# Four weight-block sums of a Strassen-like product, issued on VectorE in place of GpSimd

## The edit

The function `sums` leaves GpSimd's program and enters VectorE's, with the same four operations on the same blocks, 128 x 256 elements each. `sums(0)` is issued in chunk 4 of the last tile of the first block, and `sums(n + 1)` between `O_lower(n)` and `W_lower(n + 1)`.

```diff
--- before.py
+++ after.py
@@ -491,16 +491,6 @@
                                         win_part(win_hi, 'first').bitcast(F32),
                                         ALU.subtract).then_inc(win_first_ready, 1)
 
-            def sums(n):
-                unit = lambda name: W_raw[n % 2][:, W_UNIT[name]]
-                pool.wait_ge(W_in[n % 2], 48 * (n // 2 + 1))
-                nc.gpsimd.tensor_tensor(unit("S1"), unit("A21"), unit("A22"), ALU.add).then_inc(S_done, 1)
-                nc.gpsimd.tensor_tensor(unit("S3"), unit("A11"), unit("A21"), ALU.subtract).then_inc(S_done, 1)
-                pool.wait_ge(S_done, 4 * n + 1)
-                nc.gpsimd.tensor_tensor(unit("S2"), unit("S1"), unit("A11"), ALU.subtract).then_inc(S_done, 1)
-                pool.wait_ge(S_done, 4 * n + 3)
-                nc.gpsimd.tensor_tensor(unit("S4"), unit("A12"), unit("S2"), ALU.subtract).then_inc(S_done, 1)
-
             make_ident()
             for p in range(1, NP):
                 order_k0(Unit(0, p))
@@ -515,8 +505,6 @@
                     column_max(Unit(pos, p))
             pool.wait_ge(idle_max, 2)
             nc.gpsimd.tensor_tensor(spare[0:SP, 0:1], spare[0:SP, 1:2], spare[0:SP, 1:2], ALU.mult).then_inc(idle_max, 1)
-            for n in range(NSTEP):
-                sums(n)
 
         @block.scalar
         def _(act):
@@ -839,6 +827,16 @@
                 nc.vector.tensor_tensor(x_low(st, name), x_raw(st, name), x_high(st, name).bitcast(F32),
                                         ALU.subtract).then_inc(X_ready, 1)
 
+            def sums(n):
+                unit = lambda name: W_raw[n % 2][:, W_UNIT[name]]
+                dve.wait_ge(W_in[n % 2], 48 * (n // 2 + 1))
+                nc.vector.tensor_tensor(unit("S1"), unit("A21"), unit("A22"), ALU.add).then_inc(S_done, 1)
+                nc.vector.tensor_tensor(unit("S3"), unit("A11"), unit("A21"), ALU.subtract).then_inc(S_done, 1)
+                dve.wait_ge(S_done, 4 * n + 1)
+                nc.vector.tensor_tensor(unit("S2"), unit("S1"), unit("A11"), ALU.subtract).then_inc(S_done, 1)
+                dve.wait_ge(S_done, 4 * n + 3)
+                nc.vector.tensor_tensor(unit("S4"), unit("A12"), unit("S2"), ALU.subtract).then_inc(S_done, 1)
+
             def W_lower(n):
                 dve.wait_ge(W_hi_done, 2 * n + 2)
                 nc.vector.tensor_tensor(W_lo[n % 2][:, 1:8], W_raw[n % 2][:, 1:8], W_hi[n % 2][:].bitcast(F32),
@@ -932,6 +930,8 @@
                     q_eps(n)
                     q_inv(n)
                     q_scale(n)
+                if pos == FULL and f == 4:
+                    sums(0)
                 if pos == FULL and f == 6:
                     W_lower(0)
                 if pos == FULL and f == 8:
@@ -971,6 +971,7 @@
                 leave = n > 0 and j == 0
                 O_lower(n)
                 if n + 1 < NSTEP:
+                    sums(n + 1)
                     W_lower(n + 1)
                 sum12(n)
                 if leave:
```

## What the kernel has to compute

```python
def _moe_ref(x, w_in, w_out, s, b):          # first block
    h = x @ w_in                              # (2304, 512) @ (512, 2048)
    r = np.maximum(h, 0.0)
    return (s * (r * r) + b) @ w_out

def _moe2_ref(x, w_in, w_out):               # second block, same shapes
    h = x @ w_in
    sp = np.where(h > 20.0, h, np.log1p(np.exp(np.minimum(h, 20.0))))
    return (h * np.tanh(sp)) @ w_out

def reference(...):
    x = _attn_ref(q, k, v)                    # 4 x 8 heads, 576 rows, 64 wide
    return _moe2_ref(_moe_ref(x, ...), ...)
```

## Baseline

| what | value |
|---|---|
| median of 3 runs | 837.72 us (836.5 to 839.07) |
| the profiled execution's own time | 838.56 us |
| its span | 836.7 us |
| TensorE matmul busy | 826.4 us (99%) |
| VectorE busy | 443.9 us (53%) |
| ScalarE busy | 386.9 us (46%) |
| GpSimd busy | 112.3 us (13%) |
| granted TensorE clock, mean | 1.000 |

### Its profile

The page is one execution under the profiler, slowest core; times in us unless marked ns, Lnnn a source line. Parts: engine busy times, 40 slices in busy tenths (PEclk is TensorE's granted clock), DMA queues, the critical chain, the costliest instruction groups (busy, mean ns, idle before and its releaser), DMA issues.

```text
span 836.7 us, 10832 instructions
## 1 busy us (share of the span) xinstructions
PE 826.4 (99%) x4366; PEld 709.9 (85%) x4366; DVE 443.9 (53%) x653; ACT 386.9 (46%) x656; POOL 112.3 (13%) x127
## 2 busy tenths in 40 slices
PE   8999999999999999999999999999999999999998
PEld 6788888888888889988888888988889889888896
DVE  6887656554455446543537555545455545445442
ACT  6654433332333234333236556656456655455552
POOL 5100000000000000010001231321131221131110
PEclk9999999999999999999999999999999999999999
DMA  9922201111111000000011311213411312321202
GB/s 260 343 48 57 57 12 37 42 42 35 35 36 35 14 9 18 18 22 1 1 50 29 98 51 62 90 51 100 127 51 51 101 51 89 113 76 51 76 26 76
DMA packets 88658, 53.13 MB, mean 64 GB/s; under 512 B 46112, under 2 KB 78880, under 8 KB 88608
## 3 DMA queue, kind: packets, MB, share of 16 engines
q1 hardware_dynamic: 87648, 51.33, 21.1%
q10 hardware_dynamic: 960, 1.11, 0.5%
HBM read 47.71 MB, written 4.72 MB: 63 GB/s over the span
## 4 chain that ended last, share of the span: by engine, by line
PE 92%; DMA 2%; DVE 2%; ACT 1%; POOL 1%; issue 1%; SPq 0%; DVEq 0%
PE banks L1086 24%; PE banks L1068 24%; PE banks L1143 21%; PE banks L1119 19%; PE banks L1051 2%; DMA W_raw<-in_moe_w_in_dram 2%; PE banks L1025 1%; PE banks L1038 1%; DMA k_raw<-in_k_dram 0%; ACT W_hi L576 0%; PE banks L1005 0%; ACT G L689 0%; ACT hbuf L682 0%; DVE qsum L800 0%; POOL W_raw L502 0%
## 5 line engine op out<-in xcount | busy, mean ns | idle before, releaser
L1143 PE MATMUL banks<-O_hi,G 128*128 128x512 f32 x576 | 198.0, 392 | 0.0
L1086 PE MATMUL banks<-g,wout_hi 128*128 128x512 f32 (+1 forms) x640 | 183.3, 371 | 0.0
L1086 PEld LDWEIGHTS banks<-g,wout_hi 128*128 128x128 f32 x640 | 115.1, 189 | 19.9
L1143 PEld LDWEIGHTS banks<-O_hi,G 128*128 128x128 f32 x576 | 108.1, 188 | 19.4
L1068 PE MATMUL banks<-xhi,win_hi 128*128 128x512 f32 (+1 forms) x320 | 122.8, 384 | 0.0
L1068 PE MATMUL banks<-xhi,win_lo 128*128 128x512 f32 (+1 forms) x320 | 117.9, 369 | 0.0
L1086 PE MATMUL banks<-g,wout_lo 128*128 128x512 f32 (+1 forms) x320 | 117.8, 368 | 0.0
L1068 PE MATMUL banks<-xlo,win_hi 128*128 128x512 f32 (+1 forms) x320 | 117.8, 368 | 0.0
L1119 PE MATMUL banks<-X_hi,W_hi 128*128 128x384 f32 x336 | 113.9, 339 | 3.0 <-ACT cbuf L667 1.1
L855 DVE SCALAR_TENSOR_TENSOR g_raw<-g_raw,s_col 128x512 f32<-128x512 f32 (+1 forms) x80 | 56.1, 701 | 111.4 <-ACT g_raw L595 111.2
L595 ACT ACTIVATE g_raw<-banks 128x512 f32<-128x512 f32 (+1 forms) x80 | 44.3, 554 | 151.8 <-PE banks L1086 151.0
(11 more groups left out here) (102 smaller groups left out, 1124.4 us busy)
## 6 DMA issues: line engine op xcount, KB each, us to landing
O_raw<-in_moe_w_out_dram SPq DMA_DIRECT2D x24, 512.0 KB, 3.4
W_raw<-in_moe_w_in_dram SPq DMA_DIRECT2D x24, 256.0 KB, 2.7
W_raw<-in_moe_w_in_dram SPq DMA_DIRECT2D x48, 128.0 KB, 2.8
out_dram<-xy SPq DMA_DIRECT2D x18, 256.0 KB, 2.5
kbuf<-in_k_dram SPq DMA_DIRECT2D x24, 144.0 KB, 3.1
g_flat<-in_v_dram SPq DMA_DIRECT2D x24, 144.0 KB, 3.2
win_raw<-in_moe_w_in_dram SPq DMA_DIRECT2D x3, 1024.0 KB, 11.7
wout_raw<-in_moe_w_out_dram SPq DMA_DIRECT2D x3, 1024.0 KB, 13.2
```

Source lines behind the costliest of these rows:

```text
L1086: last = nc.tensor.matmul(Y[i][:, 0:w], a[:, f, cols], g[:, slot(c), m, 0:w], start=(f == 0 and n == 0), stop=(f == FC - 1 and n == XPASS ...
L1143: last = nc.tensor.matmul(Z[i], G[n % 2][:, f, a, cols], w[n % 3][:, f, :], start=(j == 0 and f == 0 and m == 0), stop=(j == NJ - 1 and f ...
```

## On the chip

New time over old: 0.9962, so close to no change.

With the sums on VectorE the kernel took 834.17 us (median of 6 runs, 833.73 to 834.65), the kernel before 837.08 us beside it. The ratio is 0.9962, with a 95% interval of 0.9949 to 0.9975, so the change makes the kernel 0.25% to 0.51% faster. In the profiled executions the span fell from 836.7 to 832.6 us. Of that, 0.47 us lies ahead of the second block, where only `sums(0)` has moved. It can't be credited to the change: the start of the second block's first product lies anywhere between 441.7 and 443.2 us in the profiles of all kernels here.

What follows compares the result with a forecast made beforehand. TensorE was taken to bound the second block, with weight preparation counting only where weights land late. From 837.7 us, less 2.1 us of stalls, plus 0.3 us net loss in steps 0 and 1: 835.9 us, range 833.9 to 838.2 us.

Steps and rivals of the forecast that it cites:

- within 0.3%: Whole kernel: its time stays within 0.3% of the kernel before, chance 0.62; faster by over 0.3% had 0.29, slower 0.09.
- The bound: Second block: TensorE bounds nearly all 24 steps; weight preparation reaches the end time only where weights land late.
- The durations: Sums on VectorE: 0.42 us for one of 256 elements, near 1.7 us for four, against 2.9 us on GpSimd.
- The stage boundaries: TensorE's waits behind the sums' chain: about 0.8 us saved at each boundary, 0.5 us over other steps, 2.1 us in all.
- The loss in step 0: Before W_lower(1): 2.8 us more work, matmuls move about 1.9 us, step 1's 1.6 us of stalls vanish, net loss 0.3 us.
- The way to the other side: Every step: sums queue behind VectorE's work and use up slack, 0.2 us in 20 steps, about 842 us; slower, chance 0.09.

## Afterwards

### Why the forecast of 835.9 us was wrong

The forecast was 1.8 us less than the kernel before (835.9 from 837.7 us), with "within 0.3%" as the likeliest outcome. Measured are 2.9 us less (834.17 from 837.08 us), a ratio of 0.9962.

The main cause of the gain: the weights of three of the 24 steps (2, 10 and 18) land late, and there TensorE waited for the four sums. On GpSimd they took 2.93 us behind the landing at the second stage boundary; on VectorE they take 1.55 us. With these three steps' sums alone on VectorE, and the 21 others left on GpSimd, the kernel took 834.08 us, a ratio of 0.9960 to the kernel before, against 0.9962 with all 24 moved.

**The bound, right.** The forecast said that TensorE bounds the second block and that the sums reach the end time only where the landing is late. In both traces nearly every other step takes 15.64 us. Half-size sums that stayed on GpSimd (1.83 us long at the second boundary) gave 834.53 us, the same gain as the move, so it was the length that cost.

**The durations, right.** A VectorE sum of 256 elements was put at 0.42 us and measured 0.42 us. Four were put at 1.7 us and took 1.55 us, since each starts some 0.08 us before the end of the one ahead of it, where it doesn't wait for its result.

**The stage boundaries, somewhat undersized.** The forecast gave them 0.8 us each and 0.5 us to the other steps, 2.1 us. The steps behind the boundaries (9 and 10, 17 to 22) lost 1.00 and 1.32 us less, and the others outside steps 0 and 1 lost 0.45 us less, 2.8 us. The stalls behind the sums themselves had been 0.96 and 0.95 us in steps 9 and 17. The sums became 1.4 us shorter, not 1.2 us, and either was more than these stalls, so that they went away whole. More was not to be had from the sums: with them left out the kernel took 834.75 us. What is left at the boundaries, 0.68 and 0.94 us, is a wait for the landing itself, through ScalarE's first high part and its copy of product P5.

**The loss in step 0, the step that failed.** The forecast charged 1.9 us to step 0, because 1.7 us of sums and 1.1 us of high part now stand ahead of the low part of step 1's weights (`W_lower(1)`) on VectorE, less 0.9 us of slack. It let that delay swallow the stalls of step 1, gaps of 1.6 us together, for a net loss of 0.3 us. Measured is a net gain of 0.89 us in the two steps: step 0's gap grew by 0.31 us, and step 1's stalls vanished. That difference of 1.2 us is the largest error; without it the forecast would have been 834.7 us. Both halves of the step failed.

The delay was oversized because the VectorE work ahead of the sums became shorter. The sums and the high part did come in: `W_lower(1)` starts 2.60 us behind the end of the output weights' low part (`O_lower(0)`), where it had started 0.08 us before that end. But `O_lower(0)` ended 1.4 us earlier, counted from the start of the second block's first product. In the kernel before GpSimd made step 1's sums at the same time and stretched VectorE's operations. VectorE's timeline of the kernel before:

```profile
445.36 1.06 DVE L859 SCALAR_TENSOR_TENSOR g<-g_raw,b_col,g 128x512 fp32r<-128x512 f32 x1 [0.79 <-ACT g L599]
446.34 1.49 DVE L839 TENSOR_TENSOR T<-T_raw,X_hi 128x768 fp32r<-128x768 f32 x1
447.76 1.49 DVE L839 TENSOR_TENSOR xlo<-xy,X_hi 128x768 fp32r<-128x768 f32 x1
449.18 0.95 DVE L839 TENSOR_TENSOR T<-T_raw,X_hi 128x768 fp32r<-128x768 f32 x1
450.05 1.21 DVE L849 TENSOR_TENSOR O<-O_raw,O_hi 128x1024 fp32r<-128x1024 f32 x1
```

And of the kernel after, the last four of these operations:

```profile
445.56 0.95 DVE L827 TENSOR_TENSOR T<-T_raw,X_hi 128x768 fp32r<-128x768 f32 x1
446.43 0.95 DVE L827 TENSOR_TENSOR xlo<-xy,X_hi 128x768 fp32r<-128x768 f32 x1
447.30 0.95 DVE L827 TENSOR_TENSOR T<-T_raw,X_hi 128x768 fp32r<-128x768 f32 x1
448.16 1.22 DVE L847 TENSOR_TENSOR O<-O_raw,O_hi 128x1024 fp32r<-128x1024 f32 x1
```

The three subtractions take 0.95 us each where two had taken 1.49 us, and the operation ahead of them takes 0.75 us in place of 1.06 us, which together is the 1.4 us. That leaves a delay of 1.3 us, less the 0.9 us of slack: about 0.4 us. The gap in front of step 1's first product grew by 0.31 us. With only step 1's sums on VectorE, and so GpSimd idle at this place, it was again 1.26 us. With GpSimd made to add scratch blocks beside VectorE's sums the subtractions took 1.36 us, this gap was 2.20 us and the kernel took 840.12 us. The rows with 1.49 us were there to be read before the change; the forecast took the durations of the kernel before as fixed, though the change took away what stretched them.

Nor was it the delay that removed step 1's stalls. They were a wait for the sums of step 2, which land late like those at the boundaries, and the move shortened these sums too. With the sums of steps 2, 10 and 18 alone on VectorE step 0's gap stayed at 0.96 us, nothing was delayed, and the two steps lost 0.92 us in place of 2.14 us. The forecast counted this gain only as cover for a loss, and the loss was mostly not there.

**The way to the other side, right to be put low.** Slower would have come if the sums used up the slack of ordinary steps. They don't: steps 2 to 8 and 11 to 16 of the changed kernel have no excess at all. With the sums made twice an ordinary step took 0.46 us longer for 1.6 us of added work, so that about 1.1 us of slack was left.

What stays open: the profiled executions lost 3.66 us of waits, the medians differ by 2.91 us. The profiled execution of the kernel before took 838.56 us, 1.5 us over its median, and single boundaries varied by half a microsecond between profiles, which could cover the difference but wasn't followed up. Why the weights land at somewhat different times from one profile to the next stays open too.

### What to carry to other kernels

- Look for the steps in which an input lands late, and price a change there first. Three steps of 24 held the whole gain. Issuing the load behind three stores in place of five, 2.7 us earlier at the second boundary, removed the stalls of two of them at their root (833.03 us; with the sums still on GpSimd 833.65 us).
- When work leaves GpSimd for VectorE, price the VectorE operations beside it anew. Read the longest and the shortest duration of one form, not the mean: 1.49 us beside GpSimd's sums and 0.95 us without them.
- A shortened piece of work pays only what was waited for it. The sums became 1.4 us shorter, and the waits behind them at the boundaries were 0.96 and 0.95 us. The 1.55 us that are left cost next to nothing, since ScalarE is busy for 1.5 us beside them.
- When a stall disappears, name what removed it. A delay ahead of it and a shorter wait behind it look alike in a forecast's sum, but one costs time and the other gives it back.

### What the runs showed of the hardware

A float32 tensor_tensor on VectorE with both inputs in SBUF becomes longer beside a GpSimd tensor_tensor. With GpSimd adding scratch blocks of 256 elements the addition was 0.41 us at two sizes, 0.42 to 0.83 us at 256 elements and 0.95 to 1.36 us at 768. Beside the real sums it was 0.95 to 1.49 us at 768 elements and 1.23 to at most 1.82 us at 1024. The addition did not grow with the size of the operation.

The stretch hits both sides: a GpSimd sum took 0.74 us alone and up to 1.80 us beside VectorE. Which side is hit goes by which operation started first. In the kernel before, `O_lower` started ahead of a GpSimd sum here and kept its 1.23 us, and the sum took 1.72 us:

```profile
479.07 1.23 DVE L849 TENSOR_TENSOR O<-O_raw,O_hi 128x1024 fp32r<-128x1024 f32 x1 [0.90 <-ACT O_hi L581]
...
479.17 1.72 POOL L497 TENSOR_TENSOR W_raw<-W_raw 128x256 f32<-128x256 f32 x1 [11.92 <-DMA W_raw<-in_moe_w_in_dram]
```

Where the GpSimd sum had started first, `O_lower` lost the more the shorter ago that was: it took 1.77 us behind a sum that had started 0.06 us earlier (at 605.99 us), 1.57 us behind one of 0.24 us earlier (621.73 us), 1.46 us behind one of 0.36 us earlier (526.22 us), and 1.23 us behind those of 0.6 us and more. So the loss is the time that the running operation still has to go, and its size follows from the moment of the start and not from the length of the operation that waits.

The Trainium skill says in the page "SBUF — State Buffer", section "SBUF: two separate sides", that VectorE and GpSimd share one pair of ports, an exclusive lock and not a split of bandwidth: of a VectorE operation with two SBUF inputs and a GpSimd operation that reads SBUF, the one that starts first holds the pair for its whole instruction, and the other is blocked. The traces here agree, by the losses of 0.54, 0.34 and 0.23 us that shrink with the head start of the other side. The time that the lock was held isn't read off exactly: a GpSimd sum of 0.74 us cost `O_lower` nothing once it was 0.6 us old.
